# Expert-choice search by eight-tile products: counts, place products and slot splits of an attention + two-MoE kernel rearranged

**Trace summary.** The page is one execution under the profiler, slowest core; times in us unless marked ns, Lnnn a source line. Parts: engine busy times, 40 slices in busy tenths (PEclk is TensorE's granted clock), DMA queues, the critical chain, the costliest instruction groups (busy, mean ns, idle before and its releaser), DMA issues.

```text
span 2045.4 us, 29586 instructions
## 1 busy us (share of the span) xinstructions
PE 1980.7 (97%) x11092; PEld 1681.7 (82%) x11092; DVE 1459.6 (71%) x2538; ACT 702.2 (34%) x1266; POOL 979.6 (48%) x943
## 2 busy tenths in 40 slices
PE   9993999999999999999999999999999999999997
PEld 7983888899888888888887888888888888888885
DVE  7767887762586877777677777777677767676774
ACT  4550323234243333333433333333343333333332
POOL 9742111256275445445556455445445554454442
PEclk9995999899999999999999999999999999999999
DMA  8732222233022222222322222222232122112110
GB/s 280 242 103 74 78 102 75 89 133 128 1 70 72 67 62 65 74 63 68 115 79 62 71 67 69 66 67 65 71 108 74 60 70 60 57 58 61 57 39 31
DMA packets 74908, 166.32 MB, mean 81 GB/s; under 512 B 6736, under 2 KB 45456, under 8 KB 72464
## 3 DMA queue, kind: packets, MB, share of 16 engines
q1 hardware_dynamic: 69392, 129.84, 20.4%
q0 software_dynamic: 5376, 34.61, 4.7%
HBM read 149.65 MB, written 14.78 MB: 80 GB/s over the span
## 4 chain that ended last, share of the span: by engine, by line
PE 85%; DVE 5%; POOL 1%; issue 1%; ACT 0%; DMA 0%; DVEq 0%; ACTq 0%; POOLq 0%
PE bank L826 81%; PE bank L975 2%; PE bank L925 1%; PE bank L995 1%; DVE reached L1549 1%; DVE w_lo L1477 0%; POOL out_dram L1995 0%; DVE slot L1446 0%; PE bank L981 0%; PE bank L1147 0%; DVE choice L177 0%; DVE w_lo L1482 0%; DVE u L1791 0%; DVE best L157 0%; DMA x_in<-x_dram,home 0%
## 5 line engine op out<-in xcount | busy, mean ns | idle before, releaser
L1980 POOL TENSOR_TENSOR w1s_lo<-w_part,w1s_hi 128x768 fp32r<-128x768 f32 x92 | 171.4, 1863 | 727.6 <-ACT w1s_hi L1296 727.6
L826 PE MATMUL bank<-hs_hi,w2s_hi 128*128 128x512 f32 x1104 | 431.1, 390 | 0.0
L826 PE MATMUL bank<-hs_hi,w2s_lo 128*128 128x512 f32 x1104 | 429.6, 389 | 0.0
L826 PE MATMUL bank<-hs_lo,w2s_hi 128*128 128x512 f32 x1104 | 429.6, 389 | 0.0
L826 PE MATMUL bank<-xs_hi,w1s_hi 128*128 128x512 f32 x1012 | 394.4, 390 | 3.3 <-DVE u L1791 3.0
L826 PE MATMUL bank<-xs_lo,w1s_hi 128*128 128x512 f32 x1012 | 393.8, 389 | 0.0
L826 PE MATMUL bank<-xs_hi,w1s_lo 128*128 128x512 f32 x1012 | 393.8, 389 | 0.0
L1329 ACT ACTIVATE hs_hi<-c 128x512 fp32r<-128x512 f32 x184 | 116.4, 633 | 655.3 <-DVE c L1801 655.3
L1791 DVE TENSOR_TENSOR u<-bank,u 128x512 f32<-128x512 f32 x368 | 244.6, 685 | 103.8 <-PE bank L826 103.8
L826 PEld LDWEIGHTS bank<-hs_hi,w2s_lo 128*128 128x128 f32 x1104 | 207.2, 188 | 43.1
L826 PEld LDWEIGHTS bank<-hs_lo,w2s_hi 128*128 128x128 f32 x1104 | 207.3, 188 | 42.5
(11 more groups left out here) (255 smaller groups left out, 3088.7 us busy)
## 6 DMA issues: line engine op xcount, KB each, us to landing
w_part<-moe_w_dram SPq DMA_DIRECT2D x184, 384.0 KB, 3.5
rows_in<-rkv_rows_dram SPq DMA_DIRECT2D x24, 576.0 KB, 5.2
rkT<-rk_turned_dram SPq DMA_DIRECT2D x24, 512.0 KB, 4.0
share<-share_dram SPq DMA_DIRECT2D x23, 512.0 KB, 3.7
xs_dram<-next_lo SPq DMA_DIRECT2D x20, 256.0 KB, 2.0
x_dram<-x_rows SPq DMA_DIRECT2D x24, 192.0 KB, 5.0
w_raw<-moe_w_dram SPq DMA_DIRECT2D x2, 1536.0 KB, 6.6
xs_lo<-xs_dram SPq DMA_DIRECT2D x6, 512.0 KB, 3.6
```

Source lines behind the costliest of these rows:

```text
L826: done = nc.tensor.matmul(out_tile, a, b, start=first and n == 0, stop=last and n == len(terms) - 1, skip_group_check=True)
L1980: tt(w1s_lo[g % 2][:, 0:2 * DT], w1_part[g % 2][:], w1s_hi[g % 2][:, 0:2 * DT].bitcast(F32), ALU.subtract).then_inc(w1s_lo_done, 1)
```

**Starting point.**

| what | value |
|---|---|
| median of 3 runs | 2047.69 us (2046.15 to 2048.56) |
| the profiled execution | 2047.14 us, span 2045.4 us, mean granted clock 0.977 |
| PE busy | 1980.7 us (97%) |
| DVE busy | 1459.6 us (71%) |
| ACT busy | 702.2 us (34%) |
| POOL busy | 979.6 us (48%) |
| chain that ended last | PE 85%, DVE 5%, POOL 1%, issue 1% |
| L975, count products, 128x16 by 8 columns, in 120 to 560 us | 1344, 45.2 us busy |
| L995, place products, in 120 to 560 us | 192, 14.7 us busy |

**Task.**

```python
def _moe_ref(x, w_gate, w1, w2):          # x is 3072 x 384, E = 8, F = 1024
    cap = N // E                          # 384
    logits = x @ w_gate
    order = np.argsort(-logits.flatten())
    for idx in order:                     # greedy: best logit first
        tok, e = (int(idx) // E, int(idx) % E)
        if assigned[tok] >= 0 or counts[e] >= cap:
            continue
        assigned[tok] = e
        counts[e] += 1
    for e in range(E):
        mask = assigned == e
        out[mask] = np.maximum(x[mask] @ w1[e], 0.0) @ w2[e]

def _moe2_ref(x, w_gate, w1, w2):         # P: softmax-like, 8 Sinkhorn rounds
    for e in range(E):
        out += P[:, e:e + 1] * (np.maximum(x @ w1[e], 0.0) @ w2[e])
```

**Change tried.** In phases three to seven `count` becomes `cross_count`: three products, each with the marks of eight tiles (128 x 128) as weights and the choices of eight tiles and eight experts (64 columns) as data. The result holds the cross terms of different tiles as well; VectorE masks them (`same_tile`), sums over the tiles (`own_tile`), and a further fp32 product with `same_digit` folds the 128 rows to 16 digits (`fold`). One triple runs between `cross_count` and `fold`, and another between `fold` and `step`. `homes` is cut into its four parts with one triple after each of the first three and the rest behind the fourth. `split_slots` gets by with four VectorE operations in place of six, and the conversion to an integer is no longer a tensor_scalar operation. GpSimd's splits of the second weights that follow the phases are issued before the fetch of the next first weights. `AHEAD_FROM` moves the early preparation of the next pair of the dense MoE two groups later.

```diff
@@ declarations @@
+            CROSS = P // NJ
+            same_tile = sb(temps, "same_tile", [P, CROSS])
+            same_digit = sb(temps, "same_digit", [P, NJ])
+            cross = sb(temps, "cross", [P, E, CROSS])
+            own_tile = sb(temps, "own_tile", [P, E])
+            cross_ps = banks[3][:, 3 * E:3 * E + E * CROSS].rearrange("p (e t) -> p e t", t=CROSS)
...
-            AHEAD_FROM = 6
+            AHEAD_FROM = 8
@@ TensorE @@
+                    def cross_count(n):
+                        for a in range(T // CROSS):
+                            pe.wait_ge(reached_ready, 2 * n + (1 if CROSS * (a + 1) <= T // 2 else 2))
+                            tiles = slice(CROSS * a, CROSS * (a + 1))
+                            last = nc.tensor.matmul(cross_ps, reached[:, tiles].rearrange("p t j -> p (t j)"), choice[:, :, tiles],
+                                                    start=(a == 0), stop=(CROSS * (a + 1) == T))
+                        last.then_inc(counted, 1)
+
+                    def fold(n):
+                        pe.wait_ge(crossed, n - LAG * SEARCHES + 1)
+                        nc.tensor.matmul(count_ps, same_digit[:], own_tile[:], start=True, stop=True).then_inc(folded, 1)
...
-                    def homes(c):
...
+                    def homes_between(c, s, first, last):
+                        for part in range(PLACE_PARTS):
+                            homes_part(c, part)
+                            stop = last if part == PLACE_PARTS - 1 else min(first + part + 1, last)
+                            triples(s, min(first + part, last), stop)
...
-                            count(n)
-                            if i == 0:
-                                triples(s - 1, LATE, 48)
+                            if p < LAG:
+                                count(n)
                             else:
-                                triples(s, BEGIN[i], BEGIN[i] + 1)
+                                cross_count(n)
+                            if p >= LAG:
+                                if i == 0:
+                                    triples(s - 1, LATE, 47)
+                                else:
+                                    triples(s, BEGIN[i], BEGIN[i] + 1)
+                                fold(n)
+                                if i == 0:
+                                    triples(s - 1, 47, 48)
+                                else:
+                                    triples(s, BEGIN[i] + 1, BEGIN[i] + 2)
                             step(n, i)
                             if i == (0 if p == 1 else 1) and c >= 0:
                                 rank_prefix(c)
                             if i == (3 if p == 1 else 5) and c >= 0:
-                                homes(c)
-                            triples(s, BEGIN[i] + (1 if i else 0), BEGIN[i + 1])
+                                homes_between(c, s, BEGIN[i] + 2, BEGIN[i + 1])
+                            else:
+                                triples(s, BEGIN[i] + (2 if i else 0), BEGIN[i + 1])
...
-                    homes(E - 2)
-                    triples(s, 24, 37)
+                    homes_between(E - 2, s, 24, 37)
...
-                    homes(E - 1)
-                    triples(s + 1, 15, 37)
+                    homes_between(E - 1, s + 1, 15, 37)
@@ VectorE @@
-                        own.after(own.do(tt(slot_f[:], rank[:], mine[:, j], ALU.mult)))
-                        own.after(own.do(ts(slot[:], slot_f[:], -1.0, None, ALU.add)))
-                        own.do(ts(slot_split[:, 0], slot[:], P - 1, None, ALU.bitwise_and))
-                        own.after(own.do(ts(slot_split[:, 1], slot[:], P.bit_length() - 1, None, ALU.arith_shift_right)))
-                        own.after(own.do(nc.vector.tensor_copy(slot_part[:], slot_split[:])))
+                        own.after(own.do(stt(slot[:], rank[:], float(P - 1), mine[:, j], ALU.add, ALU.mult)))
+                        own.after(own.do(tt(slot_low[:], slot[:], place_mask[:], ALU.bitwise_and)))
+                        own.do(stt(slot_part[:, 0], slot_low[:], 1.0, slot_low[:], ALU.mult, ALU.max))
+                        own.after(own.do(tt(slot_part[:, 1], slot[:], slot_low[:], ALU.subtract)))
...
-                        own.after(own.do(tt(is_tile[:], tile_rows(slot_part[:, 1], CT), places[:, 0:CT], ALU.is_equal)))
+                        own.after(own.do(stt(is_tile[:], tile_rows(slot_part[:, 1], CT), 1.0 / P, places[:, 1:CT + 1], ALU.mult, ALU.is_equal)))
...
                             dve.wait_ge(counted, n + 1)
-                            tt(full[0:NJ, :], count_ps, room[0:NJ, :], ALU.is_ge).then_inc(full_ready, 1)
+                            if p < LAG:
+                                tt(full[0:NJ, :], count_ps, room[0:NJ, :], ALU.is_ge).then_inc(full_ready, 1)
+                            else:
+                                own.after(own.do(tt(cross[:], cross_ps, same_tile[:].unsqueeze(1).to_broadcast([P, E, CROSS]), ALU.mult)))
+                                reduce(own_tile[:], cross[:], AX.X, ALU.add).then_inc(crossed, 1)
...
+                            if p >= LAG:
+                                dve.wait_ge(folded, n - LAG * SEARCHES + 1)
+                                tt(full[0:NJ, :], count_ps, room[0:NJ, :], ALU.is_ge).then_inc(full_ready, 1)
@@ GpSimd @@
-                    fetch_w1(E - 2)
                     for f in range(FT):
                         need(pool, hidden_ready, FT * (PHASES - LAG) + f)
                         w2_low(pool, PHASES - LAG, f, f + 1)
+                    fetch_w1(E - 2)
                     fetch_w2(E - 2)
```

More of the change, by code:

```diff
@@ L659, in attention_moe_kernel @@
             slot = sb(temps, "slot", [P, T], I32)
-            slot_split = sb(temps, "slot_split", [P, 2, T], I32)
+            slot_low = sb(temps, "slot_low", [P, T], I32)
+            place_mask = sb(temps, "place_mask", [P, T], I32)
             slot_part = sb(temps, "slot_part", [P, 2, T], BF16)
@@ L715, in attention_moe_kernel @@
             ranked, tokens_ready, places_ready, homes_ready = (sem(late, n) for n in ("ranked", "tokens_ready", "places_ready", "homes_ready"))
+            crossed, folded, fold_made = sem(late, "crossed"), sem(late, "folded"), sem(late, "fold_made")
             dve2, pool2 = sem(late, "dve2"), sem(late, "pool2")
@@ L987, in rank_prefix, with homes_part @@
                         nc.tensor.matmul(ranks_ps[:, j:j + 1], before_bf[:], mine_total[:, j:j + 1], start=True, stop=True).then_inc(ranked, 1)
-                    def homes(c):
[L990 to L994, removed]
+                    def homes_part(c, part):
+                        if part == 0:
+                            pe.wait_ge(tokens_ready, 2 * c + 2)
+                            need(pe, home_ready, c)
+                        pe.wait_ge(places_ready, PLACE_PARTS * c + part + 1)
+                        for t in range(part * T // PLACE_PARTS, (part + 1) * T // PLACE_PARTS):
                             last = nc.tensor.matmul(home_ps, is_place[:, :, t], token_at[:, :, :, t].rearrange("p a s -> p (a s)"),
                                                     start=(t == 0), stop=(t == T - 1))
-                        last.then_inc(homes_ready, 1)
+                        if part == PLACE_PARTS - 1:
+                            last.then_inc(homes_ready, 1)
+                    def homes_between(c, s, first, last):
[3 more added lines that the diff above has]
+                            triples(s, min(first + part, last), stop)
                     def phase(p):
@@ L1163, in group @@
                                     turn_row(g, between[j].index(stop))
+                    pe.wait_ge(fold_made, 1)
                     for p in range(PHASES):
@@ L1657, in _ @@
                     own.do(nc.vector.memset(ones_row[:], 1.0))
+                    own.do(reduce(same_tile[:], ident[:].rearrange("p (t j) -> p t j", j=NJ), AX.X, ALU.add))
+                    reduce(same_digit[:], ident[:].rearrange("p (t j) -> p j t", j=NJ), AX.X, ALU.add).then_inc(fold_made, 1)
+                    own.do(nc.vector.memset(place_mask[:], P - 1))
                     for part in (best_of_open, key_flip, key_bits, key_upper, choice_equal, choice_count):
```

**Outcome.** The edit hardly moved the run time (+0.28%).

The changed kernel takes 2053.51 us (2051.54 to 2057.18, 8 runs), the kernel before beside it 2047.84 us (2045.80 to 2050.33, 8 runs): ratio 1.0028, 95% interval 1.0018 to 1.0037. It is slower by about 5.7 us, where 17 us less had been forecast. The profiled execution took 2053.38 us, span 2051.7 us (before 2047.14 and 2045.4 us).

The account below looks back on a forecast made before the run. The prediction took TensorE to bound the searches of phases three to seven, with VectorE becoming the bound after the change. Its terms, 9 + 5 + 3 = 17 us saved, gave 2030.5 us, with a range of 2019 to 2042.

Parts of the forecast that it names:

- What the products cost: Searches: three products (0.22 us, a little more for 64 columns) and fold (0.1 us) replace 0.72 us, saving some 0.37 us each.
- 9 of the 15 us saved on TensorE would be kept: Phases three to seven: 15 us saved over 40 searches, but VectorE becomes the bound at about 27.5 us, so 9 count.
- The stall named as the way to a slower kernel: Mask and fold late behind VectorE's splits: 0.5 us stall per search, 5 us lost, clock 5 us more; 2055 us, slower 0.05.
- The 5 us for the clock: Place products of later phases: triples between them may keep the granted clock up; half of 10 us counted.
- The 3 us behind the phases: Behind the phases: VectorE's 6.52 us tensor_scalar goes and GpSimd's splits start earlier, ending TensorE's 2.96 us idle; 3 us.

**Why the prediction was wrong.**

The kernel was forecast to get 17 us faster and got 5.7 us slower. The main cause is the exchange of the counts: with the counts of before put back, and all else as changed, the kernel took 2045.23 us, a ratio of 0.9991 to the kernel before, where the whole change has 1.0028. The exchange takes work from TensorE, but it makes TensorE wait for VectorE within each search. At full granted clock the searches of a phase went from 35.51 us to 36.2 us and more, and the ends of the phases lost another 4.7 us.

- **What the products cost** was right in its sum. It was forecast that three products and the fold would save TensorE some 0.37 us per search against the 24 products. On the chain of waits the three products take 0.10 us and the fold about 0.2, where the 24 took 0.72, so about 0.4 us. The two parts were off and made up for each other (a little more than 0.22 us had been expected of the products and 0.1 of the fold). TensorE's busy time in a phase fell by 2.2 us for the same FFN products, where 3 had been forecast.
- **The step that failed: 9 of the 15 us saved on TensorE would be kept.** The forecast set sums of busy time against the length of a stretch: VectorE's 24.5 us of 30 would become about 27.5, TensorE's 30 would shrink to 27, and the longer sum would be the new length. (The 30 us were not a phase either: the searches of one took 35.5 us, with TensorE busy for 35.2 and VectorE for 29.1.) That VectorE would take over was right, how was not: the sum takes it that each engine works through its share without waiting for the other. VectorE's addition was about as expected (29.1 to 31.4 us). But TensorE's idle time in the searches of a phase rose from 0.3 to 3.3 us (measured at full clock, with the transposes of the rows moved out of the way), more than the 2.2 us saved. A search now goes from VectorE to TensorE and back three times and not twice, and the mask stands behind the splits in VectorE's queue. In the chain of waits of such a phase TensorE had 29.8 us and VectorE 5.7; now it is 14.5 and 20.8, though VectorE is still idle nearly 5 us. Two runs support this from both sides. The mask product done twice (9.6 us more on VectorE) made the kernel some 11 us slower than the changed one, a part of it by a lower clock. Some 2 us of splits less per phase made a phase's searches 34.95 to 35.16 us long in place of 36.2 to 36.4, at the same clock.
- **The stall named as the way to a slower kernel happened.** The prediction gave it 2055 us and a chance of 0.05, for a stall of 0.5 us in every search behind VectorE's splits. What came is a wait of TensorE for the mask's sum in 16 of 40 searches, 10.5 us in all, 0.66 us each. The price was in the text. The chance was not worked out from VectorE's queue, which could be read in the trace of before: splits lay between the marking of the tokens and the comparison in most searches. That the time came out near 2055 us is in part luck, as half of the loss lies at the ends of the phases, which this way did not contain.
- **What was left out: the ends of the phases.** With the shorter search VectorE starts its train of five weight splits 2.36 us after the list of rows, where it was 2.81 us, and GpSimd's third gather, 3.1 us after the list in both, now falls later into that train: 0.71 us behind its start in place of 0.27. The gather took 2.5 us in place of 1.1, and TensorE waited 2.4 us for the rows in each of three phases, with products that VectorE's closing chain needs behind the wait. The ends cost 4.7 us in the profile: 3.3 us of VectorE's waits for these products, most of it in two ends where TensorE's granted clock was near half, and some 0.4 us in each of three for two small VectorE operations beside GpSimd's late work. With the transposes moved behind the tallies the ends fell from 7.3, 6.8 and 5.7 us to 5.4 each and the kernel gained about 2.7 us (ratio 1.0015), so this is a part of the loss and not all of it.
- **The 5 us for the clock**, from cutting the place products apart, are not shown. Over whole executions the mean granted clock was 0.975 to 0.978 with the change and 0.974 to 0.979 before. In the profile of the changed kernel the clock of the searches was higher than before in three phases of five, worth about as much as the searches lost at equal clock, but it was 0.77 and 0.75 in two of the ends, where it had been 1.00. With the place products cut apart and the old counts one profile still had 0.87 in three phases of five. The size was off too: at 0.87 a phase's searches took 3.7 to 3.8 us longer before, and not 5.
- **The 3 us behind the phases** did not come. The tensor_scalar is gone, but its replacements were held up by GpSimd's splits as well. The new order made the hold-up short enough for TensorE, and put the rows of the next expert behind two weight fetches: a wait of 2.96 us for VectorE became one of 3.18 us for rows. With the old order of the fetch one of the new operations took the same 6.52 us, and the ratio was 1.0036 (1.0024 to 1.0049), not to be told from that of the change.

What stays open: why a gather takes 2.5 us when it starts later in VectorE's train of splits, whether cutting the place products apart moves the clock at all, and what the later preparation of the next pair in the dense MoE does by itself. It was not tried alone; from the end of phase seven on, the profiles took 1636.9 us before, 1637.9 with the change and 1638.8 with the old counts, so no gain shows there.

**What to carry to other kernels.**

Where two engines hand a small result back and forth, count the trips and what stands ahead of each in the queue of the engine that receives it; busy sums of either engine do not give the length. Work taken from the busier engine can be lost again, as here, if it is paid for with a further trip through the other one. When a stage gets shorter, look at what its length had hidden (here a gather of rows), and at what stands in order behind the new wait.

**What the runs showed of the hardware.**

A VectorE operation on 128 x 24 that takes 0.18 us by itself took 0.91 to 1.04 us while GpSimd ran five splits in 5.19 us, and 6.52 us while GpSimd ran six in 5.78 us. The 6.52 us were measured for a tensor_scalar with one input in SBUF and for a tensor_tensor with two; a scalar_tensor_tensor with two took 0.91 us in the first case. The Trainium skill, page "SBUF — State Buffer", section "Who interferes with whom", states that a DVE instruction with two SBUF inputs contends with a GpSimd instruction that reads SBUF; the rows of the operations with two inputs agree. The tensor_scalar, with one, was held up as long.

GpSimd's indirect gather of rows took 0.95 to 1.12 us in most places and 2.5 to 2.7 us in some. In phases three to seven of all eight profiles the third gather of an expert goes by when it starts against VectorE's train of five splits (2.4 us): started ahead of the train it took 0.95 us, 0.25 to 0.27 us into it 1.10 to 1.12 us, and 0.52 to 0.72 us into it 2.5 to 2.7 us. The long one shown above ended 0.83 us after the last split (322.83 + 2.52 = 325.35 us, 323.05 + 1.47 = 324.52 us). The cause behind this was not tested.

Behind a wait of TensorE of 2.4 us at the end of a phase its granted clock had a mean of 0.51 over 3.5 us in one case and of 0.61 over 4.3 us in another, near the lower of its two levels (1.2 GHz), and of 1.00 in a third.
